# RWKV-style opening on one core: reordered loads and a rearranged first attention unit

**Profiler page.** One profiled execution on the slowest core, in us unless ns is written; L12 is line 12 of the kernel. 1 busy time (PEld: TensorE's weight loads), 2 busy tenths in 40 slices (PEclk: granted clock), 3 DMA queues, 4 the chain that ended last, 5 costly groups with the idle time before them and its releaser, 6 DMA issues.

```text
span 731.2 us, 21764 instructions
## 1 busy us (share of the span) xinstructions
PE 700.9 (96%) x9800; PEld 673.0 (92%) x9800; DVE 416.2 (57%) x731; ACT 259.5 (35%) x516; POOL 63.0 (9%) x123
## 2 busy tenths in 40 slices
PE   4769979999999999999999999999999999999998
PEld 4769969999999999999999999999999999989998
DVE  3788788763974268651885339652686515331312
ACT  1445655414433233242424144243333235321211
POOL 3401101001010011000110010100111000000000
PEclk9999999999999999999999999999999999999999
DMA  7755320023001221024000231023000001000000
GB/s 227 220 192 182 92 86 3 2 91 86 34 4 57 71 48 41 2 58 117 34 2 2 63 113 39 3 58 102 18 35 3 1 10 39 1 1 1 33 0 33
DMA packets 17565, 40.23 MB, mean 55 GB/s; under 512 B 2336, under 2 KB 8480, under 8 KB 17472
## 3 DMA queue, kind: packets, MB, share of 16 engines
q1 hardware_dynamic: 17408, 38.77, 17.3%
q10 hardware_dynamic: 64, 0.07, 0.0%
HBM read 32.93 MB, written 4.72 MB: 51 GB/s over the span
## 4 chain that ended last, share of the span: by engine, by line
PE 88%; DVE 5%; DMA 2%; ACT 2%; issue 1%; SPq 0%; POOL 0%; DVEq 0%; ACTq 0%
PE acc L660 13%; PE acc L661 13%; PE acc L662 12%; PE hps L660 12%; PE hps L661 11%; PE hps L662 11%; PE aps L471 4%; DMA QK<-in_q 2%; PE aps L634 2%; PE aps L615 2%; PE aps L482 1%; PE aps L592 1%; PE aps L570 1%; PE aps L489 1%; DVE QK L1142 1%
## 5 line engine op out<-in xcount | busy, mean ns | idle before, releaser
L1369 DVE SCALAR_TENSOR_TENSOR hid_l<-hps,hid_h 128x384 fp32r<-128x384 f32 x96 | 53.4, 557 | 188.2 <-ACT hid_h L1028 187.8
L1028 ACT ACTIVATE hid_h<-hps 128x384 fp32r<-128x384 f32 x96 | 47.2, 492 | 207.9 <-PE hps L662 207.7
L660 PE MATMUL hps<-in_h,w_h 128*128 128x384 f32 x288 | 98.8, 343 | 0.8 <-DVE in_l L1351 0.8
L660 PE MATMUL acc<-w_h,hid_h 128*128 128x384 f32 x288 | 96.7, 336 | 0.4 <-DVE hid_l L1369 0.4
L661 PE MATMUL hps<-in_l,w_h 128*128 128x384 f32 x288 | 96.8, 336 | 0.0
L662 PE MATMUL hps<-in_h,w_l 128*128 128x384 f32 x288 | 96.8, 336 | 0.0
L661 PE MATMUL acc<-w_l,hid_h 128*128 128x384 f32 x288 | 96.7, 336 | 0.0
L662 PE MATMUL acc<-w_h,hid_l 128*128 128x384 f32 x288 | 96.4, 335 | 0.0
L1142 DVE TENSOR_TENSOR QK<-QK,T 112x768 f32<-112x768 f32 x80 | 77.0, 971 | 11.9 <-PE aps L471 9.9
L1497 POOL TENSOR_TENSOR T<-T 112x384 f32<-112x384 f32 (+4 forms) x80 | 44.4, 557 | 456.0 <-DVE QK L1142 229.1
L990 ACT ACTIVATE tmp<-hps 128x384 f32<-128x384 f32 x64 | 31.5, 493 | 131.7 <-PE hps L662 131.6
(11 more groups left out here) (134 smaller groups left out, 1232.7 us busy)
## 6 DMA issues: line engine op xcount, KB each, us to landing
QK<-in_k SPq DMA_DIRECT2D x16, 336.0 KB, 3.7
QK<-in_q SPq DMA_DIRECT2D x16, 336.0 KB, 4.5
T<-in_alpha SPq DMA_DIRECT2D x16, 336.0 KB, 4.4
vt<-in_v SPq DMA_DIRECT2D x16, 288.0 KB, 3.2
raw<-in_w_ch SPq DMA_DIRECT2D x6, 768.0 KB, 6.6
out<-x SPq DMA_DIRECT2D x24, 192.0 KB, 2.0
QK<-in_q_odd SPq DMA_DIRECT2D x16, 168.0 KB, 4.0
raw_k<-in_w_k SPq DMA_DIRECT2D x3, 512.0 KB, 4.8
```

The costliest lines, as they stand in the source:

```text
L660: pe.matmul(o, a[0], b[0], start=first, stop=False)
L1028: nc.scalar.activation(hid[0][:, f % 2, :], hps[f % 2][:, 0:HT], ACT.Relu).then_inc(s_rel2, 1)
L1369: nc.vector.scalar_tensor_tensor(out=hid[1][:, f % 2, :], in0=hps[f % 2][:, 0:HT], scalar=0.0, in1=hid[0][:, f % 2, :].bitcast(F32), op0=A ...
```

**Starting point.**

| quantity | value |
|---|---|
| time, median of 3 runs | 732.85 us (732.6 to 733.78) |
| the profiled execution | 732.94 us, span in the profile 731.2 us |
| PE busy | 700.9 us, 96% of the span |
| DVE busy | 416.2 us, 57% |
| ACT busy | 259.5 us, 35% |
| POOL busy | 63.0 us, 9% |
| PE idle in the windows from 0 to 50 us | 19.9 us (busy 1.51, 7.34, 7.61, 7.83 and 5.78 us in the five) |

**Reference program.**

```python
def _attn_ref(q, k, v, alpha):            # (4, 8, 768, 48) each
    state = np.zeros((B, H, D, D)); y = np.zeros_like(q)
    for t in range(S):
        state = alpha[:, :, t, :, None] * state + np.einsum('bhd,bhe->bhde', k[:, :, t], v[:, :, t])
        y[:, :, t] = np.einsum('bhd,bhde->bhe', q[:, :, t], state)
    return y

def _moe_ref(x, mu_k, mu_r, w_k, w_v, w_r):            # x is y, heads side by side: (4, 768, 384)
    x_prev = np.concatenate([np.zeros((B, 1, D)), x[:, :-1, :]], axis=1)
    xk = mu_k * x + (1.0 - mu_k) * x_prev
    xr = mu_r * x + (1.0 - mu_r) * x_prev
    k = np.maximum(xk @ w_k, 0.0)                      # w_k (384, 1024)
    v = k * k @ w_v                                    # w_v (1024, 384)
    return 1.0 / (1.0 + np.exp(-(xr @ w_r))) * v       # w_r (384, 384)

def _moe2_ref(x, U, V, w_ch1, w_ch2):
    u = x + (x.transpose(0, 2, 1) @ U @ V).transpose(0, 2, 1)
    return u + np.maximum(u @ w_ch1, 0.0) @ w_ch2      # w_ch1 (384, 1536), w_ch2 (1536, 384)
```

**Modification.** In unit 0 alone:

- The lowest step of T is multiplied by VectorE, ahead of the doubling of Q that needs it, and no longer by GpSimd.
- At the top level VectorE updates K of both parts by itself (112x384 each), and then Q, where one operation had done both (112x768).
- `end_chunks` goes block by block in the order in which K's three copies to tokens arrive, each group of four waiting for its own copy; four regions of its output are laid elsewhere in PSUM, so that no region waits for another.
- `from_states` waits for nine operations of the state's chain and no longer for eleven (the last two make the carry to the next unit).
- VectorE's copies of the odd heads and its two low parts of w_k are in another order, and one copy (48x768) goes to ScalarE.
- On SyncE's queue, half of w_v and the odd q of unit 1 are loaded behind the moves of y; the high parts of w_v are made later, and V is held in another buffer, its low part made by VectorE in the eighth step of the channel mix.

```diff
             T_2 = early(first, "T_2", [P, 2 * S])
-            early(first, "beside_raw_2", [P, 2 * F2 * DM - 7 * S])
+            V_raw = early(first, "beside_raw_2", [P, 2 * F2 * DM - 7 * S])[0:R, 0:S]
             kw, rw, vw, w1w = [early(first, f"raw_{name}", [P, *shape]) for name, shape in (
...
         tmp = sb("tmp", [P, 2, HT])
-        x1_flat = x1[:].rearrange("p c d -> p (c d)")
-        V_raw = x1_flat[0:R, 0:S]
...
         def ds_block(n, c, z):
+            if opens(n):
+                i, at = (((0, 0), (0, NP * D), (1, 0)), ((2, 0), (2, NP * D), (4, 0)))[z][c]
+                return opening[i][:, at:at + NP * D]
             i, at = (((0, 0), (0, NP * D), (1, 0)), ((1, NP * D), (2, 0), (2, NP * D)))[z][c]
-            return (acc if opens(n) else aps)[i][:, at:at + NP * D]
+            return aps[i][:, at:at + NP * D]
...
         s_q2, s_k2, s_a2, s_o2 = (pair(f"second_{n}_loaded") for n in "qkao")
+        s_last = sem("queries_doubled_last")
         s_dg, s_Ke = pair("even_diagonal"), pair("K_even_ready")
...
             sp.wait_ge(s_k2[1], 16)
-            load_part(vw, w_v, 0, F1 // 2, s_wv[0])
+            sp.dma_start(part(T_2[0:HR], 0), alpha[0, 1, 0]).then_inc(s_a2[0], 16)
             sp.wait_ge(s_q2[1], 16)
-            sp.dma_start(part(T_2[0:HR], 0), alpha[0, 1, 0]).then_inc(s_a2[0], 16)
-            sp.wait_ge(s_wv[0], 16)
             sp.dma_start(part(T_2[0:HR], 1), alpha[0, 1, 1]).then_inc(s_a2[1], 16)
-            sp.wait_ge(s_a2[0], 16)
+            move_split(0)
+            sp.wait_ge(s_split, 32)
             for g in range(2):
                 sp.dma_start(odd(units[1].q_odd(), g), q_odd[0, 1, g]).then_inc(s_o2[g], 16)
-            sp.wait_ge(s_a2[1], 16)
-            move_split(0)
+            load_part(vw, w_v, 0, F1 // 2, s_wv[0])
+            sp.wait_ge(s_o2[1], 16)
             load_part(vw, w_v, F1 // 2, F1 // 2, s_wv[1])
+            sp.wait_ge(s_wv[0], 16)
+            for g in range(2):
+                load_v(1, g)
             sp.dma_start(u_sb[:], U).then_inc(s_U, 16)
             sp.wait_ge(s_wv[1], 16)
-            for g in range(2):
-                load_v(1, g)
-            sp.wait_ge(s_split, 32)
             load_part(w1w, w_ch1, 0, 1, s_w1[0])
...
                 load_v(2, g)
+            sp.wait_ge(s_vst, 3)
             load_part(w2w, w_ch2, 0, F2 // 3, s_w2[2])
...
                         loaded(pe, n, s_ldk, g)
+                        if g == 0 and n == 1:
+                            pe.wait_ge(s_st, st_count(1))
                         if g == 0 and n == 2:
...
                     pe.wait_ge(s_ldv[g], 16 * (n + 1))
+                if opens(n):
+                    kept(pe, n, ML, 1)
+                    kept(pe, n, LV, 1)
+                    for j in range(2 * NC):
+                        m, c = j // HC, j % HC
+                        if j % NP == 0:
+                            pe.wait_ge(s_kt, j // NP + 1)
+                        for z in range(2):
+                            keys = slice(z * HS, (z + 1) * HS)
+                            for e in range(2):
+                                mm = pe.matmul(ds_block(n, c, z)[e * HS:e * HS + D, m * D:(m + 1) * D],
+                                               u.k_tok()[keys, j, e, :], vt[m // 2][keys, m % 2 * HC + c, e, :],
+                                               start=True, stop=True)
+                    mm.then_inc(s_ds, 1)
+                    return
                 pe.wait_ge(s_kt, kx_count(n + 1))
-                if opens(n):
-                    kept(pe, n, ML, 0)
-                    kept(pe, n, LV, 1)
                 for c in range(HC):
                     if c == HC - 1:
-                        pe.wait_ge(s_dsb, n + 1)
+                        pe.wait_ge(s_dsb, n)
                     for m in range(NP):
...
                 u = unit(n)
-                pe.wait_ge(s_st, st_count(n + 1))
+                pe.wait_ge(s_st, 2 * NT - 3 if opens(n) else st_count(n + 1))
                 pe.wait_ge(s_own, len(OWN) * (n + 1))
...
                 run(steps)
-                for n in range(NR + NK, NR + NK + NK // 2):
-                    act.wait_ge(s_wv[0], 16)
-                    high(n, *PIECES[n][:2])
                 act.wait_ge(s_y, 2)
...
                 keep_rest(0, 0, False)
-                keep_rest(0, 1, True).then_inc(s_x, 1)
+                keep_rest(0, 1, True)
+                act.wait_ge(s_xe, 2)
+                keep_rest(0, 0, True).then_inc(s_x, 1)
...
                     if t == 0:
-                        if opens(s):
-                            act.wait_ge(s_vst, 3)
                         if half == 0:
...
-                act.wait_ge(s_wv[1], 16)
-                for n in range(NR + NK + NK // 2, NE):
+                for n in range(NR + NK, NE):
+                    act.wait_ge(s_wv[(n - NR - NK) // (NK // 2)], 16)
                     high(n, *PIECES[n][:2])
...
             attend_first(levels(0))
-            steps = together(attention(1), later_weights(), HIGHS, NK // 2 + N1)
+            steps = together(attention(1), later_weights(), HIGHS, NK + N1)
             step = stepper(steps)
...
+            def last_doubles(n):
+
+                u, l = unit(n), LV - 1
+                for side, of, done in ((left, u.K, s_qk), (right, u.Q, (s_last, s_last))):
+                    for g in range(2):
+                        dve.wait_ge(s_lv[g], (LV - 1) * n + l)
+                        dve.wait_ge(s_T[g], LV * n + l)
+                        B, x = 1 << l, side(part(of(), g), l)
+                        t_end = u.T[0:HR, g * S:(g + 1) * S]
+                        at = B - 1 if side is right else 2 * B - 1
+                        by = t_end[:, at:S:2 * B].unsqueeze(2).to_broadcast([HR, S // (2 * B), B])
+                        nc.vector.tensor_tensor(x, x, by, ALU.mult).then_inc(done[g], 1)
+
             def update_k(n, g):
...
                         if opens(n):
+                            t_odd, t_even = (x(part(unit(n).T[0:HR], g), 0) for x in (right, left))
+                            dve.wait_ge(s_Ke[g], 1)
+                            nc.vector.tensor_tensor(t_odd, t_odd, t_even, ALU.mult).then_inc(s_T[g], 1)
                             double(n, 0, g)
...
                 for l in range(2, LV):
+                    if opens(n) and l == LV - 1:
+                        last_doubles(n)
+                        yield
+                        return
                     for g in range(2):
...
                 dve.wait_ge(s_y, 3 * n + 3)
-                nc.vector.tensor_copy(xT[rows, 0, 1:1 + HT], y_all[rows, HT:2 * HT])
-                nc.vector.tensor_copy(
-                    xT[0:D, 1:KT, 1:1 + HT],
-                    y_all[rows, 2 * HT:].rearrange("p (i t) -> p i t", t=HT)).then_inc(s_xe, 1)
+                nc.vector.tensor_copy(xT[rows, 0, 1:1 + HT], y_all[rows, HT:2 * HT]).then_inc(s_xe, 1)
...
                 low(NR)
+                keep_odd(0)
                 low(NR + 1)
-                keep_odd(0)
                 next(other)
...
+            def v_low(f):
+                if f == F1 - 1:
+                    dve.wait_ge(s_vst, 2)
+                    nc.vector.tensor_tensor(v_stack[2 * R:3 * R, :], V_raw, v_stack[0:R, :].bitcast(F32),
+                                            ALU.subtract).then_inc(s_vst, 1)
+
             def smalls():
...
-            channel_mix(0, 0, step, FIRST_DVE, finish_first)
+            channel_mix(0, 0, step, FIRST_DVE, finish_first, v_low)
             run(steps)
...
                 t = unit(n).T[0:HR]
-                for l in range(LV):
+                for l in range(1 if opens(n) else 0, LV):
                     B = 1 << l
...
                         if l == LV - 1:
+                            if opens(n):
+                                pool.wait_ge(s_last, g + 1)
                             to = T_end[:, g * 2 * NT:(g + 1) * 2 * NT]
...
                 low(n)
-            pool.wait_ge(s_plo, NR)
-            pool.wait_ge(s_vst, 2)
-            nc.gpsimd.tensor_tensor(v_stack[2 * R:3 * R, :], V_raw, v_stack[0:R, :].bitcast(F32),
-                                    ALU.subtract).then_inc(s_vst, 1)
-            pool.wait_ge(s_vst, 3)
             run(attention(1))
...
-HIGHS = [0, 0, 1, 1, 1, 1, 1, 0, 1, 2, 0, 0, 0, 0]
+HIGHS = [0, 0, 1, 2, 1, 1, 1, 0, 1, 3, 0, 0, 0, 0]
 LOWS = [0, 0, 0, 1, 1, 1, 1, 1, 1, 2, 0, 0, 0, 1, 0]
...

```

**After the run.** New time over old: 0.9984, so close to no change.

The changed kernel takes 731.10 us (median of 20 runs, 729.65 to 734.71), the kernel before 732.58 us (median of 20, 731.27 to 733.93): a ratio of 0.9984, with a 95% interval of 0.9976 to 0.9992. That is 1.2 us, or 0.16%, less. Timed again beside other runs of the kernel before, it had 730.83 us and a ratio of 0.9976 (0.9961 to 0.9992), 1.8 us less. The profiled execution shows more, a span of 728.1 us where the one of before had 731.2 us; a good part of that difference is luck, as the experiments show.

What follows compares the result with a forecast made beforehand. The prediction took unit 0's serial chain through VectorE and TensorE in the first 50 us to set when the channel mix begins, with TensorE nearly always busy behind it. Its terms summed to 2.3 us, giving 730.6 us, between 729.6 and 732.0.

Steps and rivals of the forecast that it cites:

- four terms of the opening's chain: Unit 0, first 50 us: VectorE's multiply of T, split top update, chunk-end products by copies, earlier products from the states; 2.3 us.
- the band that had 0.22: Whole kernel: the time stays within 0.2% of the kernel before, chance 0.22.
- Lowest T on VectorE: Unit 0: VectorE waits 0.94 us for GpSimd's lowest T; its own multiply costs about 0.5 us, so 0.45 us go.
- Top update: Unit 0, top level: second K ready after about 1.0 us instead of 1.82; little gained beyond 0.45 us, T_end awaiting Q.
- products by copies: Unit 0, chunk ends: of 2.20 us behind all copies, only about 0.75 us stay behind the last; 1.4 us go.
- Nine operations: Unit 0: two carry operations no longer hold up the products from the states; up to 0.75 us, half counted.
- the first two terms: Unit 0: lowest T multiplied by VectorE, 0.45 us, and chunk-end products grouped by K's copies, 1.4 us.
- the third: Unit 0: products from the states no longer wait for two carry operations; half of up to 0.75 us.
- The step that failed: Behind the opening: TensorE is nearly always busy, so what the chain gains should reach the end.
- The pace of TensorE: Equal products 0.32 us apart until 55 us, 0.18 afterwards; if the faster pace comes no earlier, the gain is about half.
- The loads: SyncE's queue: w_v high parts come later but ahead of use; later loads meet idle queues before they are needed.
- The strongest way to the other side: First channel mix: w_v parts and loads behind them come late, hold up TensorE by 4 us, giving 734.5 us.

**Why the prediction was right in direction and too large in size.**

The prediction was 730.6 us, 2.3 us less than before, as the sum of four terms of the opening's chain. The time came out at 731.1 us, inside the range, and 1.2 us less by the ratio (0.9984, 0.9976 to 0.9992). It was called faster by over 0.2% with a chance of 0.74; at 0.16% it lies in the band that had 0.22.

**The main cause of the outcome.** The chain of unit 0, the part of the kernel that runs ahead of the first channel mix, is 2.0 us shorter, and 1.1 us of it is given back by one stop of TensorE in the first channel mix. From VectorE's product with T on K to the unbroken row of gate products it took 38.15 and 38.26 us in two profiles of the kernel before, and 36.13 and 36.22 us in two of the changed one. From the first product with w_k to the scores of unit 2 it took 60.91 and 60.96 us before, and 61.98 and 62.06 us after. That leaves 0.9 us, within the interval of the measured 1.2 us (0.6 to 1.8).

**Lowest T on VectorE, predicted 0.45 us: 0.31 us.** VectorE's own multiply occupies 0.6 us from start to next start where it had waited 0.9; with T back on GpSimd alone the stretch took 1.50 us instead of 1.19. At the top level 0.24 us of it were left (16.59 against 16.83 us behind the product on K).

**Top update and products by copies, predicted 1.4 us for the second and nearly nothing for the first: 1.16 us together.** From the first top update to the state's chain it took 6.55 us before and 5.39 after. With the products behind all copies again it was 6.28 us, so grouping is worth 0.9; with Q and K updated together it was 5.37 us. The predicted 1.4 us took it that only the last third of the products, 0.75 us, stays behind the last copy. But TensorE can begin the first group only behind its last turn of K, and 1.2 us of products still stood behind that copy.

**Nine operations, predicted as half of 0.75 us: 0.78 us.** From the state's chain to the products from the states it took 4.31 us before and 3.53 after, because TensorE's own chunks ended 0.2 us ahead of the ninth operation. The reason for counting half, that the own chunks end about then, shows in other profiles: with eleven operations back they were stopped for 2.80 us and ended last.

At the start of the products from the states 2.2 us are won (27.68 us behind the product on K before, 25.50 after), and 0.15 us is lost up to the gate. The terms as written add to 2.2 us (0.45, 1.4 and 0.375), the prediction says 2.3. So the sum was nearly right for the chain, but by luck in part: the first two terms were 0.2 us each too large, and the third 0.4 us too small.

**The step that failed** is the one ahead of the sum: that behind the opening TensorE is nearly always busy, so what the chain gains should reach the end. The stretch behind has a stop of its own. In unit 1's scores of the first channel mix TensorE stops behind 15 of 96 products, and from these 96 to the next level's it took 5.84 and 5.94 us in the two profiles of the changed kernel, 4.85 us in both of the kernel before. That is 1.0 to 1.1 us, nearly all that this stretch lost. TensorE waits there for its next 256 instructions: all 30 stops of this kind in 14 profiles stand a multiple of 256 of its instructions apart and end 2.2 to 2.9 us behind the start of a 16 KB instruction transfer, and sixteen products added ahead moved this one by sixteen products. It came with the new order of loads: it is in all seven profiles with these loads and nothing put in ahead, also in the kernel before with the new loads alone (0.51 us), and in none of the three with the old. A lower clock further on cost nothing in this pair: in one profile of the changed kernel the granted clock was 0.50 from 100 to 105 us, where the kernel before kept its pace, and yet from the third of unit 1's levels to the scores of unit 2 it took 44.82 against 44.73 us.

**The pace of TensorE** was named as what might take back half. It is rather noise on top: the gate's products and the level behind them took 7.00 and 7.13 us in the kernel before, 5.76 and 7.04 us in the changed one. The first profile of the changed kernel had the lucky value, and its span, 3.1 us shorter than that of the kernel before, overstates the gain. The prediction wondered at 0.32 us a product under a granted clock of 1.00; the trace of the kernel before holds no clock value ahead of 55.9 us, and 12 turns of K took 2.50 us in its opening, as under a recorded 0.50 in another run, against 1.31 us later. It ran at the lower level until then.

**The loads** were said to come late but still ahead of use, with nothing gained or lost. Alone, in the kernel before, they don't change the time (0.9999, 0.9988 to 1.0010), but they bring the stop above. With the old order back in the changed kernel the time was 731.87 us (0.9987, 0.9976 to 0.9999), and the chain took 38.25 us in the one profile there is, 1.6 us of the loss where a stop of 2.58 us let TensorE's own chunks end last. The same stop was 2.80 us in a run with the new loads, so it isn't shown that the short chain needs them. The strongest way to the other side, w_v late by 4 us with TensorE held up, did not occur, but a hold-up of 1 us in the first channel mix did, through the instructions and not through w_v.

**What to carry to other kernels.**

A chain that is shortened ahead of a dense stretch gives its gain only if that stretch keeps its length: compare the stretch behind too, in two profiles of each kernel. Where TensorE runs hundreds of small products in a row, look for stops between its own instructions ("issue"), and count instructions between them: in this kernel they stand a multiple of 256 apart, and adding instructions ahead moves them to other products, for better (0.28 us) or worse (1.40 us). For terms under 1 us, measure from an event on the chain, not from the span: landing of the first loads and TensorE's pace moved the span by 0.5 and 1.3 us.

**What the runs showed of the hardware.**

- TensorE stopped between two of its own products for 0.19 to 2.80 us in each of the 14 profiles, 30 times in all, at places a multiple of 256 of its instructions apart (weight loads and waits counted), 2.2 to 2.9 us behind the start of a 16 KB instruction transfer. In the own chunks it did so in eleven profiles, each time behind 46 of 96; the other three are the two with instructions added at the start, and the new loads alone.
- With fourteen products put ahead of the levels the granted clock was 0.99 from 5 to 10 us and 0.50 from 10 to 30 us, while TensorE was busy with the levels for 16.24 of 20 us. The row of granted clock in the kernel before showed 1.00 for a stretch that ran at the lower level (12 turns in 2.50 us in both).
- Sixteen added products in a gap made the gate and the level behind it 1.2 to 2.5 us shorter, and the ratio to the kernel before was 0.9969 where the changed kernel had 0.9984 and 0.9976: 0.5 to 1.1 us, less than the intervals are wide.
